# The decay table of linear attention made by scans on VectorE instead of by a round trip through DRAM

## The edit

The DRAM tensor, the two writes and the two overlapping reads are left out. GpSimd makes `anti`, a 128 x 128 square with ones on its anti-diagonal. A scan along a row, `x[j] = lam * x[j-1] + anti[p, j]`, gives the row of the decay table, zeros up to the one and powers behind it, in all partitions at once: one scan for each head. Four more scans, running products from 1.0, make `qscale`. They are placed behind the first chunk's product of scores and decay. For the scans lam comes in once more, repeated over all partitions (`lam_sb` grows from 4 to 12 columns). The four first pairs of loads, which had the table's write and read between them, are now issued in one go. TensorE's filler transposes behind the first scores go from 24 to 6. `zrows` is zeroed later on GpSimd.

```diff
-        powers_dram = nc.dram_tensor("powers_dram", [2, HP * 2 * P], F32).ap()
...
-        pw, zrows = lay(TEMP, TEMP + 7168, ("pw", [P, HP, 2 * P]), ("zrows", [P, D]))
-        qscale = pw[:, :, P:2 * P]
+        qscale, zrows, anti = lay(TEMP, TEMP + 7168, ("qscale", [P, HP, P]), ("zrows", [P, D]), ("anti", [P, P]))
...
-        def decay_rows(eng, a):
-
-            eng.wait_ge(s["powers_done"], 1)
-            eng.dma_start(powers_dram[a:a + 1, :], flat(pw[a * DH:a * DH + 1, :, :])).then_inc(powers_out[a], 16)
-            eng.wait_ge(powers_out[a], 16)
-            powers = bass.AP(powers_dram.tensor, a * HP * 2 * P, [[1, P], [2 * P, HP], [1, P]])
-            eng.dma_start(decay[:, a, :, :], powers).then_inc(s["decay_in"], 16)
-
...
-            for t in range(2):
-                load_qk(t)
-                load_kv(t)
-            decay_rows(sp, 0)
-            for t in range(2, RING):
+            for t in range(RING):
                 load_qk(t)
                 load_kv(t)
...
             pool.memset(ident[:, :], 0.0).then_inc(s["zeros_done"], 1)
-            pool.memset(zrows[:, :], 0.0).then_inc(s["zeros_done"], 1)
+            pool.memset(anti[:, :], 0.0).then_inc(s["zeros_done"], 1)
             pool.wait_ge(s["zeros_done"], 2)
...
+            pool.affine_select(out=anti[:, :], in_=anti[:, :], compare_op=ALU.not_equal, fill=1.0, base=1 - P,
+                               pattern=[[1, P]], channel_multiplier=1).then_inc(s["anti_done"], 1)
+            pool.memset(zrows[:, :], 0.0).then_inc(s["zeros_done"], 1)
...
-            pool.wait_ge(s["decay_in"], 32)
+            pool.wait_ge(s["decay_done"], H)
...
-            decay_rows(act, 1)
...
-            link(dve.memset(pw[:, :, 0:P - 1], 0.0))
-            link(dve.memset(pw[:, :, P - 1:P], 1.0))
             for x in state:
                 link(dve.memset(x, 0.0))
+
+            def powers(out, lam, seeds, start, op):
+                return dve.tensor_tensor_scan(out, lam.to_broadcast([P, P]), seeds, start, ALU.mult, op)
+
             dve.wait_ge(s["lam_in"], 16)
-            link(dve.tensor_copy(pw[:, :, P:P + 1], lam_sb[:, :].unsqueeze(2)))
-            n = 1
-            while n < P:
-                ins = dve.tensor_tensor(pw[:, :, P + n:P + 2 * n], pw[:, :, P:P + n],
-                                        pw[:, :, P - 1 + n:P + n].to_broadcast([P, HP, n]), ALU.mult)
...
-            dve.wait_ge(s["powers_done"], 1)
+            dve.wait_ge(s["anti_done"], 1)
+            for a in range(2):
+                for pair in range(HP):
+                    h = HP + a * HP + pair
+                    powers(decay[:, a, pair, :], lam_sb[:, h:h + 1], anti[:, :], 0.0, ALU.add).then_inc(s["decay_done"], 1)
...
-            dve.wait_ge(s["decay_in"], 32)
+            dve.wait_ge(s["decay_done"], H)
             decayed_scores(0)
+            for pair in range(HP):
+                powers(qscale[:, pair, :], lam_sb[:, pair:pair + 1], anti[:, :], 1.0, ALU.bypass).then_inc(s["scale_done"], 1)
+            dve.wait_ge(s["scale_done"], HP)
...
             scores(0)
-            keep_warm(24)
+            keep_warm(6)
```

More of the change, by code:

```diff
@@ L154, in mixer_kernel @@
         omu_sb = sb("omu_sb", [P, 2, KD])
-        lam_sb = sb("lam_sb", [P, HP])
+        lam_sb = sb("lam_sb", [P, HP + H])
         logits = sb("logits", [P, NT, E + 1])
@@ L197, in mixer_kernel @@
         psT = [psX, psL]
-        names = ("lam_in powers_done decay_in ident_done zeros_done wg_in"
+        names = ("lam_in anti_done decay_done scale_done ident_done zeros_done wg_in"
                  " mu_in omu_done qs_done scores_ps AT_done kdec_done update_ps"
@@ L212, in mixer_kernel @@
         raw0_in = [sem(f"s_raw0_in{i}") for i in range(CH)]
-        powers_out = [sem(f"s_powers_out{i}") for i in range(2)]
         o_out = [sem(f"s_o_out{i}") for i in range(3)]
@@ L405, in _ @@
             decayed_k(1)
+            pool.wait_ge(s["zeros_done"], 3)
             for a in range(2):
@@ L719, in _ @@
             dve.wait_ge(s["logits_done"], FIRST + NT)
-            dve.wait_ge(s["zeros_done"], 2)
+            dve.wait_ge(s["zeros_done"], 3)
             dve.wait_ge(s["iotas_done"], 13)
@@ L1182, in _packed @@
     k, v = (x.reshape(b, h, chunks, P, d)[:, :, :, ::-1].reshape(b, h, s, d) for x in (k, v))
-    lam = _np.asarray(inputs["lam"])
+    lam = _np.asarray(inputs["lam"]).reshape(h // 2, 2).T
     small = _np.concatenate([inputs["moe_w_gate"], inputs["moe_w_local"]], axis=1)
@@ L1188, in _packed @@
         "kv": _np.concatenate([by_token(k), by_token(v)], axis=2),
-        "lam2": _np.repeat(lam.reshape(h // 2, 2).T, d, axis=0),
+        "lam2": _np.concatenate([_np.repeat(lam, d, axis=0), _np.repeat(lam.reshape(1, -1), P, axis=0)], axis=1),
         "w_gl": small.reshape(-1, P, small.shape[1]).transpose(1, 0, 2).reshape(P, -1),
```

## The computation

```python
rel = pos[:, None] - pos[None, :]
Dmask = np.where(rel >= 0, lam[:, None, None] ** rel[None, :, :], 0.0)
lam_pow = lam[:, None, None] ** (pos[None, :, None] + 1)
for b in range(nb):
    intra = np.einsum('bhic,bhjc->bhij', qb, kb) * Dmask[None]
    intra = np.einsum('bhij,bhjd->bhid', intra, vb)
    inter = np.einsum('bhid,bhde->bhie', qb * lam_pow[None], kv_state)
    out[:, :, sl] = intra + inter
    kb_dec = kb * rev_pow[None]
    kv_state = lam_block[None, :, None, None] * kv_state + np.einsum('bhsd,bhse->bhde', kb_dec, vb)
...
x = _moe_ref(x=x, **moe_kwargs)          # 8 experts, one of them per token
return _moe2_ref(x=x, **moe2_kwargs)
```

## Baseline

| what | value |
|---|---|
| time, median of 3 | 473.73 us (473.35 to 474.17) |
| span of the profiled execution (its own time is not listed apart) | 471.9 us |
| TensorE busy | 443.7 us, 94% |
| VectorE busy | 263.5 us, 56% |
| ScalarE busy | 193.6 us, 41% |
| GpSimd busy | 94.7 us, 20% |
| bytes moved | 70.88 MB, mean 150 GB/s |
| share of the chain of waits: TensorE | 90% |
| share of the chain of waits: DMA | 4% |

### One profiled run, no edit

How to read it: one execution, slowest core, us unless ns; L and a number is a source line. 1 busy time by engine, 2 the same in 40 slices (tenths; PEclk the granted TensorE clock), 3 DMA queues, 4 the chain that set the end, 5 groups by cost and what they waited for, 6 DMA issues and landing times.

```text
span 471.9 us, 8162 instructions
## 1 busy us (share of the span) xinstructions
PE 443.7 (94%) x2895; PEld 399.7 (85%) x2896; DVE 263.5 (56%) x421; ACT 193.6 (41%) x306; POOL 94.7 (20%) x102
## 2 busy tenths in 40 slices
PE   6799998579999999999999992899999999999997
PEld 6798897578989898989898981798899889889985
DVE  2776895673747474748383835885154454615401
ACT  1134332063636363635353532786245344624400
POOL 2535760421414141414141410000000000000000
PEclk9899999799999999999999997899999999999999
DMA  6999973153565756565658404400100010010001
GB/s 214 408 401 341 344 303 113 45 174 142 187 264 174 281 188 267 186 258 186 259 189 344 156 22 144 146 1 0 46 24 0 22 44 0 0 44 22 1 22 44
DMA packets 28476, 70.88 MB, mean 150 GB/s; under 512 B 3170, under 2 KB 4194, under 8 KB 28452
## 3 DMA queue, kind: packets, MB, share of 16 engines
q1 hardware_dynamic: 22946, 57.95, 33.8%
q0 software_dynamic: 2816, 9.18, 5.2%
q10 hardware_dynamic: 2690, 3.44, 2.0%
HBM read 59.79 MB, written 10.76 MB: 150 GB/s over the span
## 4 chain that ended last, share of the span: by engine, by line
PE 90%; DMA 4%; DVE 2%; issue 1%; POOL 1%; SPq 1%; ACT 0%; DVEq 0%; POOLq 0%; ACTq 0%
PE bank L1038 24%; PE bank L1040 24%; PE bank L1039 24%; PE bank L967 3%; PE bank L943 2%; PE bank L956 2%; PE bank L977 2%; PE bank L985 2%; PE bank L1049 2%; PE bank L931 2%; DMA keep<-y_dram 1%; PE bank L992 1%; DMA decay<-powers_dram 1%; POOL slot_col L420 1%; DMA powers_dram<-pw 1%
## 5 line engine op out<-in xcount | busy, mean ns | idle before, releaser
L1038 PE MATMUL bank<-xh,wh 128*128 128x256 f32 x256 | 72.6, 284 | 2.4 <-DVE xl L790 2.4
L806 DVE TENSOR_TENSOR wl<-raw,wh 128x1024 fp32r<-128x1024 f32 x64 | 73.4, 1219 | 1.6 <-ACT wh L508 1.6
L1040 PE MATMUL bank<-xh,wl 128*128 128x256 f32 x256 | 72.6, 283 | 0.0
L1039 PE MATMUL bank<-xl,wh 128*128 128x256 f32 x256 | 72.6, 283 | 0.0
L508 ACT ACTIVATE wh<-raw 128x1024 fp32r<-128x1024 f32 x64 | 61.7, 1052 | 1.5 <-issue 1.4
L1038 PEld LDWEIGHTS bank<-xh,wh 128*128 128x128 f32 x256 | 49.2, 192 | 3.0 <-DVE xl L790 2.7
L1038 PE MATMUL bank<-wh,hh 128*128 128x512 f32 x128 | 50.7, 396 | 0.0
L1039 PE MATMUL bank<-wl,hh 128*128 128x512 f32 x128 | 50.0, 391 | 0.0
L1040 PE MATMUL bank<-wh,hl 128*128 128x512 f32 x128 | 50.0, 390 | 0.0
L1039 PEld LDWEIGHTS bank<-xl,wh 128*128 128x128 f32 x256 | 49.2, 192 | 0.3
L1040 PEld LDWEIGHTS bank<-xh,wl 128*128 128x128 f32 x256 | 49.2, 192 | 0.0
(11 more groups left out here) (161 smaller groups left out, 842.9 us busy)
## 6 DMA issues: line engine op xcount, KB each, us to landing
raw<-in_w_dram SPq DMA_DIRECT2D x64, 512.0 KB, 6.3
qk_sb<-in_qk_dram SPq DMA_DIRECT2D x12, 512.0 KB, 6.7
kv_sb<-in_kv_dram SPq DMA_DIRECT2D x12, 512.0 KB, 5.6
x_dram<-keep ACTq DMA_DIRECT2D x12, 256.0 KB, 5.8
keep<-y_dram SPq DMA_DIRECT2D x12, 256.0 KB, 5.8
out_dram<-o_sb SPq DMA_DIRECT2D x12, 256.0 KB, 2.0
raw<-in_w_k_dram SPq DMA_DIRECT2D x4, 512.0 KB, 10.0
raw<-in_w_v_dram SPq DMA_DIRECT2D x4, 512.0 KB, 7.5
```

What stands on the lines that cost most here:

```text
L806: dve.tensor_tensor(parts[1 - p][1][:, c, :], raw[:, c, :], parts[1 - p][0][:, c, :].bitcast(F32), ALU.subtract).then_inc(s["part_l"], 1)
L1038: pe.matmul(ps, lhsT=a_high, rhs=b_high, start=start, stop=False)
L1039: pe.matmul(ps, lhsT=a_high, rhs=b_low, start=False, stop=False)
L1040: return pe.matmul(ps, lhsT=a_low, rhs=b_high, start=False, stop=stop)
```

## Forecast, written ahead of the run

The prediction took the decay table's DRAM round trip to bound the start, with TensorE passing the shift on. Table 7.0 us earlier, less 0.8 lost, plus 1.0 from the clock, about 7.2 us: 466.5 us, range 464.6 to 468.8.

## Timing with the edit

New time over old: 0.986, so faster.

The time fell from 473.62 us (473.35 to 474.17) to 467.97 us (467.89 to 469.54), four executions of each kernel, a ratio of 0.986 with a 95% interval of 0.9814 to 0.9906: 5.65 us less, where 7.2 us had been forecast. The span of the profiled executions fell from 471.9 to 466.2 us.

A forecast was written before the change was run, and what follows sets the result against it.

The forecast's parts named there:

- The main cause: Kernel start: only the decay table's DRAM write, 3.16 us, and read, 4.32 us, hold the kernel up, until 13.09 us.
- That the shift would be passed on: From 20 to 60 us: TensorE is busy all the time, so a shift at the start reaches the end.
- The strongest way out: 20 to 60 us: if transfers bound chunks and weights, time ends near 474.5 us; at most a microsecond of this expected.
- The table's time: Kernel start: eight scans of 0.41 us from near 2.7 us make the table by about 6.0 us, 7.0 us earlier.
- the loss at the start: Second chunk's scores and first AT crowding, some tenths, plus the `qscale` scans, about half a microsecond: 0.8 us off.
- The scans for `qscale`: Before the second AT and first state: four scans, 1.6 us, hold TensorE up by about half a microsecond.
- The clock: Behind the idle stretch before 14 us: without its lower clock, about a microsecond comes back over three groups of products.

## Looking back

### Why the prediction was right, and which term was mis-sized

**The main cause.** The kernel before could not start its attention until the decay table had gone to DRAM and back: 3.16 us for the write and 4.32 us for the read, with both engines that need it, VectorE and GpSimd, idle until 13.09 us. With scans the table stands at 5.35 us and the round trip is gone; from the fourth of the twelve chunks on, all of the attention runs 5.85 us earlier. Two runs hold this apart from the cut of the filler transposes. With the filler transposes at their old 24, the scans and the new order of the loads gave a ratio of 0.9863, the same as the full change within the scatter. With the fillers alone cut to 6 and the round trip kept, the kernel took 475.9 us against 474.26 us. All runs with the scans have the new order of the loads too, so what that order gives by itself was not measured.

**That the shift would be passed on** was right. TensorE is busy for 40.00 us from 20 to 60 us in both kernels, and the last attention copy of ScalarE moved from 76.53 to 70.69 us, 5.84 us. The strongest way out, that the transfers would eat the gain because DMA runs at a share of 0.99, did not come: DMA rose to 1.00 and 382 GB/s in that stretch, and TensorE still had no gap.

**The table's time** was forecast as 7.0 us earlier and measured 7.66 us earlier, 5.35 us instead of 13.01. The price of a scan was taken as 0.41 us; a scan did take about 0.40 us, but a new one started every 0.34 us.

**The mis-sized term** is the loss at the start. The forecast had "some tenths are lost" where the second chunk's scores and the first product of scores and decay crowd the same stretch, and half a microsecond for the four scans that make `qscale`: 0.8 us together, taken off the 7.0 us of the table. TensorE's first key product, which needs the table through GpSimd, came only 4.74 us earlier (14.20 to 9.46 us), so 2.9 us of the 7.66 were lost before it, not some tenths. The reason is what the wait for the table had covered: the load of the second chunk's q and k, issued at 1.92 us, takes 6.2 us to land, at 8.1 us, and TensorE's program puts that chunk's scores in front of the first key product. The runs showed this from both sides. With the table delayed by another 2.7 us, by eight further scans in front of it, the key product started at 9.27 us, no later than without. With the fillers in front of the second scores removed, those scores began only 0.23 us earlier, and TensorE stood idle for 0.71 us until the load was in. That an earlier load or another order of TensorE's work would win these microseconds back was not tried. The prediction set one new wait in place of the old one; it should have listed when each input of the next instruction lands.

**The scans for `qscale`** were expected to cost half a microsecond, and this was right: TensorE waited 0.4 to 0.5 us for the first state (0.41 us in the timeline, 0.49 us between the groups of the chain). With these four scans moved into VectorE's idle time before the first product, that wait was gone, and TensorE ran on while the GpSimd product that the chain had blamed was still under way.

**The clock** was forecast to give a microsecond back. Before, the first three groups of products behind the idle stretch took 4.83 us (14.20 to 19.03 us), most of it at a granted clock near 0.50 (columns: stretch and length, busy time of TensorE's products and weight loads, VectorE, ScalarE and GpSimd, granted clock, DMA share, GB/s):

```profile
15.00:16.00 1.00, 1.00 (x10) 0.78 (x10) 0.99 (x3) 0.00 (x0) 1.00 (x3) 0.53 0.98 401
16.00:18.00 2.00, 2.00 (x20) 1.67 (x18) 1.97 (x2) 0.53 (x1) 1.51 (x2) 0.50 1.05 414
```

After, at a granted clock of 1.00, they took 3.2 us: 1.6 us less. So the sum, with what was measured, is 4.74 + 1.6 - 0.5, about 5.8 us, against 7.2 forecast.

**Luck** had a part in how near the forecast came. The losses were 2.9 + 0.5, so 3.4 us where 0.8 had been set. A table 0.66 us earlier than forecast and a clock worth 0.6 us more hid half of that error.

**The rest of the way** the shift was not constant. The first store of expert results came 4.33 us earlier, as the granted clock fell to 0.50 at the start of the experts in the kernel after. The first output store came 5.68 us earlier: in the kernel before VectorE had waited 1.33 us for a load in front of the last layer, and this wait was missing after. The change touches neither stretch, and the fall of the clock is in the trace after and in that without fillers, but not in those with 24 fillers, with the scans moved forward or with the table late. What decides it is open. So that the 5.65 us of the median is the 5.85 us of the start, give or take these two, is argued and not shown.

### What to carry to other kernels

Before a wait is taken away, list for every instruction behind it when its other inputs arrive; the gain is the distance to the latest of those, not the length of the wait. Here 7.66 us of table became 4.74 us at TensorE's first key product, because a load and the fixed order of TensorE stood behind. And where an instruction waits for several semaphores, the one that a chain of waits names can be the wrong one: here two candidates ended at 13.00 and 13.06 us, and the chain took the later one and went on to a load. Read in the program which counts the instruction asks for, and move the one suspect that is cheap to move, as the four scans were here.

### What was not expected of the hardware

**A scan beside a GpSimd product took three times as long.** The view by tile gives the shortest, median and longest of the `qscale` scans (ns), first for the kernel after, then for the same with the fillers behind the first scores put back to 24:

```profile
L638 DVE TENSOR_TENSOR_SCAN qscale<-lam_sb,anti x4: 397/406/1215, 8.7 to 9.7; 128x128 f32<-128x128 f32 x4
```

```profile
L638 DVE TENSOR_TENSOR_SCAN qscale<-lam_sb,anti x4: 397/398/414, 8.1 to 9.1; 128x128 f32<-128x128 f32 x4
```

In the first, one scan met GpSimd's second `kdec`, the product of keys and decay (9.46 to 10.63 us), and took 1215 ns. In the second, the scans were over at 9.45 us, with at most 0.2 us beside the `kdec` that began at 9.31 us, and none was long. With the scans moved forward one took 1209 ns, beside the first `kdec` (5.96 to 7.15 us); with the table late (eight more scans in front of it) the longest took 1201 ns. The product of scores and decay, which takes its scores from PSUM and only the decay from SBUF, was not slowed: two of them took 1.29 us beside a `kdec` there, as elsewhere. The Trainium skill, in "SBUF — State Buffer", section "SBUF: two separate sides", says that VectorE instructions with two SBUF inputs and GpSimd instructions that read SBUF lock a shared pair of ports for a whole instruction against each other, and that the later one waits. These traces agree: the extra 0.8 us is most of the 1.06 to 1.17 us of a `kdec`. It lay on VectorE's queue in front of the first state, for which TensorE waited 0.4 us; what the wait would be without it was not measured apart.

**TensorE's speed at the start differs from trace to trace.** The sixteen first scores, at 5.35 us in each, took 2.08 us in the kernel after, 1.62 us with the table late and 1.43 us with 24 fillers, with the same sixteen transposes of TensorE in front of them; with the four scans moved forward they began at 5.02 us and took 1.16 us. From 2.08 to 1.16 us is near the ratio of the two levels of the clock, but that it was the clock is inferred: its column reads 1.00 in these stretches in all four. Later, in the kernel after, the column does show a fall, to 0.50, at the start of the experts (columns as above):

```profile
93.00:95.00 2.00, 2.00 (x13) 2.00 (x12) 2.00 (x3) 2.00 (x3) 0.84 (x1) 0.54 0.66 184
```
